# First-layer units: order of sums, copies and splits on VectorE and ScalarE in a fused attention and MoE kernel

**Profiler page.** One profiled execution on the slowest core, in us unless ns is written; L12 is line 12 of the kernel. 1 busy time (PEld: TensorE's weight loads), 2 busy tenths in 40 slices (PEclk: granted clock), 3 DMA queues, 4 the chain that ended last, 5 costly groups with the idle time before them and its releaser, 6 DMA issues.

```text
span 1107.3 us, 19940 instructions
## 1 busy us (share of the span) xinstructions
PE 1090.8 (99%) x6752; PEld 992.7 (90%) x6752; DVE 804.6 (73%) x1402; ACT 496.0 (45%) x1127; POOL 514.8 (46%) x546
## 2 busy tenths in 40 slices
PE   7999999999999999999999999999999999999999
PEld 5888999999996889989899899999899899898997
DVE  7999675547678887776866767667776767768664
ACT  5998665667674323443323323333233333333231
POOL 7999682215257334352542625335343443524420
PEclk9999999999999999999999999999999999999999
DMA  5443001021111110111111011110110201101002
GB/s 123 103 108 92 19 1 59 1 75 40 39 39 39 37 59 20 59 46 31 57 38 57 19 57 57 38 57 19 57 57 22 73 19 57 57 19 59 18 2 85
DMA packets 67706, 52.94 MB, mean 48 GB/s; under 512 B 32576, under 2 KB 56384, under 8 KB 67648
## 3 DMA queue, kind: packets, MB, share of 16 engines
q1 hardware_dynamic: 66448, 51.93, 15.8%
q10 hardware_dynamic: 1200, 0.27, 0.1%
HBM read 49.83 MB, written 2.36 MB: 47 GB/s over the span
## 4 chain that ended last, share of the span: by engine, by line
PE 90%; DVE 3%; POOL 2%; ACT 2%; issue 2%; SPq 0%; DMA 0%; POOLq 0%; DVEq 0%
PE ps_y L1824 37%; PE ps_h L1824 29%; PE ps_g L1824 14%; PE ps_o L1824 4%; PE ps_p L1869 2%; PE ps_s L1843 2%; DVE xal L1273 1%; PE ps_s L1824 0%; POOL w1c_l L764 0%; ACT h_work L1080 0%; DVE acc L1534 0%; POOL h L771 0%; ACT h_work L1078 0%; DVE zl L1273 0%; POOL w1c_l L781 0%
## 5 line engine op out<-in xcount | busy, mean ns | idle before, releaser
L771 POOL TENSOR_TENSOR h<-u,p 128x256 f32<-128x256 f32 (+1 forms) x72 | 64.0, 888 | 447.9 <-DVE u L1474 447.9
L1497 DVE SCALAR_TENSOR_TENSOR zl<-h,zh 128x256 fp32r<-128x256 f32 (+1 forms) x256 | 204.1, 815 | 6.6 <-ACT zh L1063 6.6
L1824 PE MATMUL ps_y<-w2c_h,zh 128*128 128x512 f32 x512 | 199.8, 390 | 0.0
L1824 PE MATMUL ps_y<-w2c_l,zh 128*128 128x512 f32 x512 | 199.2, 389 | 0.0
L1824 PE MATMUL ps_y<-w2c_h,zl 128*128 128x512 f32 x512 | 198.9, 388 | 0.0
L1063 ACT ACTIVATE zh<-h 128x256 fp32r<-128x256 f32 (+1 forms) x256 | 107.0, 441 | 136.4 <-POOL h L771 59.3
L865 ACT ACTIVATE s<-ps_h 128x256 f32<-128x256 f32 (+1 forms) x72 | 29.4, 408 | 291.3 <-PE ps_h L1824 291.3
L764 POOL TENSOR_TENSOR w1c_l<-ws,w1c_h 128x1024 fp32r<-128x1024 f32 x36 | 105.2, 2923 | 53.2 <-ACT w1c_h L865 53.2
L1824 PEld LDWEIGHTS ps_y<-w2c_h,zl 128*128 128x128 f32 x512 | 96.1, 188 | 20.1
L1824 PEld LDWEIGHTS ps_y<-w2c_h,zh 128*128 128x128 f32 x512 | 96.2, 188 | 19.0
L1824 PEld LDWEIGHTS ps_y<-w2c_l,zh 128*128 128x128 f32 x512 | 96.2, 188 | 18.4
(11 more groups left out here) (330 smaller groups left out, 3045.8 us busy)
## 6 DMA issues: line engine op xcount, KB each, us to landing
rc<-in_moe_w_dram SPq DMA_DIRECT2D x64, 512.0 KB, 3.6
q_nat<-in_q_dram SPq DMA_DIRECT2D x16, 128.0 KB, 2.5
v_nat<-in_v_dram SPq DMA_DIRECT2D x16, 128.0 KB, 2.4
raw<-in_moe_w_in_dram SPq DMA_DIRECT2D x8, 256.0 KB, 3.5
raw<-in_moe_w_out_dram SPq DMA_DIRECT2D x8, 256.0 KB, 3.6
rc<-in_moe_w_in_dram SPq DMA_DIRECT2D x4, 512.0 KB, 6.1
rc<-in_moe_w_out_dram SPq DMA_DIRECT2D x4, 512.0 KB, 4.4
out_dram<-acc SPq DMA_DIRECT2D x8, 256.0 KB, 2.0
```

The costliest lines, as they stand in the source:

```text
L771: pool.tensor_tensor(h22[:, 0:n], u3[:, 0:n], p5[:, 0:n], ALU.add).then_inc(h22_done, 1)
L1497: dve.scalar_tensor_tensor(out=z_place(u, quarter, 1), in0=rows[:, 0:n], scalar=0.0, in1=z_place(u, quarter, 0).bitcast(F32), op0=ALU.max, ...
L1824: last = pe.matmul(dst, a[x], b[y], start=start and i == 0, stop=stop and i == 2)
```

**Old kernel.**

| what | value |
|---|---|
| time, median of 3 (lowest to highest) | 1111.4 us (1111.05 to 1111.86) |
| the profiled execution's own time | 1109.47 us |
| its span in the profile | 1107.3 us |
| TensorE (PE) busy | 1090.8 us, 99% |
| VectorE (DVE) busy | 804.6 us, 73% |
| ScalarE (ACT) busy | 496.0 us, 45% |
| GpSimd (POOL) busy | 514.8 us, 46% |
| chain that ended last | PE 90%, DVE 3%, POOL 2%, ACT 2%, issue 2% |

**Task.**

```python
x = attn_out.transpose(0, 2, 1, 3).reshape(B * S, H * D)      # 1152 x 512
h = x @ w_in                                                  # 512 -> 2048
g = np.maximum(h, 0.0) + np.log1p(np.exp(-np.abs(h)))         # softplus
x = (g @ w_out).astype(np.float32)                            # the first layer's result, 1152 x 512
logits = x @ w_gate
...
for e in range(8):
    h = np.maximum(x @ w1[e], 0.0)                            # 512 -> 1024
    out += P[:, e:e + 1] * (h @ w2[e])
```

**Change tried.** Units 0 and 1: VectorE computes h11 and u3 of unit 1 between the softplus steps of unit 0 and not behind them. Unit 4: ScalarE copies p5 ahead of the second and third split of weights. (Two conditions on `u >= 2` are merged, which changes nothing.) At the start of the experts, ScalarE takes the third logits and s1 of unit 8 ahead of the token split 3; VectorE splits the tokens 1 behind unit 8's work, and the second weights of unit 8 behind its last sum, where both stood ahead of its first sum. VectorE's and ScalarE's instructions are the same in number and shape.

```diff
@@ ScalarE, first layer @@
                     if V not in (1, 4):
                         take_s1(V, v)
+                    if V == 4:
+                        take_p5(V, v)
                     if u >= 2:
                         weights_hi(s + 1, u % 2, 1)
-                    if u >= 2:
                         weights_hi(s + 1, u % 2, 2)
-                    if V != 1:
+                    if V not in (1, 4):
                         take_p5(V, v)
@@ ScalarE, start of the experts @@
             tokens_b(2)
-            tokens_b(3)
             copy_logits(2)
             take_s1(4 * SL, 0)
+            tokens_b(3)
             tokens_b(4)
             take_p5(4 * SL, 0)
@@ VectorE, unit_rest @@
                     if (V, step) in ((0, ("s", "12")), (3, ("l", "12"))):
                         sum_u2(V + 1, (v + 1) % 4)
+                    if (V, step) == (0, ("l", "22")):
+                        dve.wait_ge(e_lo, 1)
+                        result_11(1, 1)
+                    if (V, step) == (0, ("s", "21")):
+                        sum_u3(1, 1)
@@ VectorE, first layer @@
                         for x in XORDER[3:]:
                             tokens_a(x)
-                        weights2_lo(2 * s + 2, 0)
                         continue
...
-                    result_11(V, v)
-                    sum_u3(V, v)
+                    if V == 1:
+                        dve.wait_ge(e_lo, 4)
+                    else:
+                        result_11(V, v)
+                        sum_u3(V, v)
                     unit_sum(V, v, "11")
@@ VectorE, start of the experts @@
-            for x in range(2):
-                tokens_b(x)
+            tokens_b(0)
             sum_u2(4 * SL, 0)
...
             result_21(4 * SL, 0)
+            weights2_lo(2 * SL, 0)
             relu_lo(4 * SL, 0, "22")
             relu_lo(4 * SL, 0, "12")
             sum_u2(4 * SL + 1, 1)
             relu_lo(4 * SL, 0, "21")
+            tokens_b(1)
```

**Effect.** About level: a run takes 0.23% less time than it did.

| | kernel before | changed kernel |
|---|---|---|
| time, median of 9 (lowest to highest) | 1111.11 us (1109.85 to 1111.87) | 1108.32 us (1107.15 to 1109.69) |
| ratio, 95% interval | | 0.9977 (0.9967 to 0.9987) |
| span of the profiled execution | 1107.3 us | 1106.4 us |

The change won 2.8 us (1.4 to 3.7 by the interval) where 4.2 were predicted. The four waits that answer to the earlier trace rows are replaced by these. The view is the changed kernel's waits of TensorE from 150 us to the end (in total, times, longest).

A forecast was written before the change was run, and what follows sets the result against it. TensorE was taken to bound the kernel, so only its idle time can be won. Terms of 1.3, 0.1 and 2.8 us sum to 4.2 us, giving 1107.2 us, range 1105.2 to 1109.6.

The forecast's parts named there:

- Units 0 and 1: Unit 1's seventh product: early h11 ends its 1.7 us wait, output matmuls still need unit 0's last split; 1.3 us won.
- Unit 4's early p5: Unit 4's P3: the 1.0 us wait for p5 goes, but TensorE then waits for bank ps_g's drain; 0.1 us won.
- The start of the experts: Layer's end, unit 8: waits of 0.7 and 1.9 us go, a p5 wait comes, clock loss may be spared; 2.8 us won.
- The waits for s and for u2 of unit 8: Experts' start: earlier s1 removes 0.7 us, splits leaving the front of VectorE's first sum remove 1.9 us.
- The new wait for p5: Unit 8's P3 waits for p5 behind a token split that waits for GpSimd; 0.5 to 1.5 us.
- the way to the other side: Between units 8 and 9: weight and token split hold unit 9's products 3 us each, low clock longer; 1113.8 us, slower 0.03.
- The clock: Behind unit 8's old wait: twelve matmuls took 0.21 us instead of 0.12; a shorter wait may spare about 1.1 us.
- s1 ahead of a token split: Layer's end, ScalarE: s1 taken before a token split removes a TensorE wait of 0.7 us.

The follow-up runs named there:

- the last kernel: Changed kernel with unit 3's first drain, unit 8's p5, unit 9's u2 and h11 earlier, token split 1 later: 1103.57 us, ratio 0.9943 to kernel before.

**Why the prediction was right in direction and range, and too high in its sum.**

The prediction said 1107.2 us (1105.2 to 1109.6), 4.2 us below the 1111.4 us it started from. Timed side by side, the changed kernel took 1108.32 us and the kernel before 1111.11 us: 2.8 us won (1.4 to 3.7 by the interval). The main cause is twofold. 0.7 us come from unit 1's early h11 and u3. The rest, 1.4 us in one pair of traces, comes from the start of the experts, where TensorE waits as long as before, but in two waits that stand 5 us apart, behind which no trace shows its clock falling. That the time lies in the range is owed to the range's width as much as to the reasons: the sum left out a wait of 1.80 us.

**Units 0 and 1: 1.3 us predicted, 0.77 measured.** The mechanism was right: h11 no longer holds the seventh product, and the output matmuls wait for unit 0's last split instead. That wait was sized at 0.4 us and was 0.82. The step that missed is the one that took the split's old end for its new one. The early u3 of unit 1 lets GpSimd add h22 at once (0.97 us at 246.90), and beside it VectorE's two splits took 1.29 us instead of 0.99. With u3 alone put back they took 0.99 again and unit 2 started 0.30 us sooner, but unit 3 did not, because unit 2's u2 then stood behind a split of weights; so this part of the loss would not have been a gain in the end. The rest of the shortfall, 0.1 us, lies in the matmuls right behind the wait: the 24 output matmuls took 5.57 us to the next unit, 5.45 before.

**Unit 4's early p5: 0.1 us predicted, none measured.** Alone, it left the next unit's start where it was (60.16 us from unit 0's first matmul, 60.10 before), and the 1.03 us wait became one of 1.43 us for the drain of a PSUM bank, 6.7 us later. The reason given was right: the drain stood at the end of a chain (GpSimd's split of weights, its sum h22, the softplus on ScalarE, then VectorE's softplus sum). The drain itself needed none of that. With it alone moved ahead in VectorE's order, the wait went and 1.66 us were won.

**The start of the experts: 2.8 us predicted, 1.43 in the first pair of traces.** The parts of the sum were these. The waits for s and for u2 of unit 8 (0.73 and 1.90 us) did go. The new wait for p5, forecast at 0.5 to 1.5 us, was 1.02; GpSimd's sum ahead of it ended 0.4 us sooner, not one. The step that failed is that the sum put unit 9's wait for its u2 at nothing: it was 1.80 us. The prediction named a hold of unit 9's products only as the way to the other side, and laid it to the weight split and a token split. The token split stands behind that u2, and the weight split took 1.26 us. What held u2 were two splits of unit 8, 3.47 us together, because GpSimd's token sums ran beside them; with those sums cut to 8 of 320 columns the two took 0.79 us and the wait was gone. The trace of the kernel before showed it: there the same two took 3.11 us, u2 of unit 9 was done 13.3 us behind unit 8's first matmul, and its product P7 started 0.15 us later. A unit 9 that begins 3.2 us earlier had to wait for it. Start to start, the waits of the stretch cost 0.90 + 2.05 us before and 1.18 + 1.96 after, which is 0.2 us more.

**The clock, about 1.1 us that "may" be spared in the prediction, carries the gain there.** Before, behind the 1.90 us wait, P3 and P4 ran at the 1.2 GHz level (from P3's start to the transposes 2.65 us against 1.59), and the transposes behind them cost 0.3 us more. After, no matmul ran at half rate. This loss varied from trace to trace of the old VectorE order: from unit 8 to unit 10 four traces took 21.69, 21.95, 22.27 and 22.98 us, the mean 22.2 (a fifth, with ScalarE's order changed, 22.97), and the changed order 20.25 to 20.27 us in four. That gives 2.0 us, and with unit 1's 0.7 it would meet the 2.8 us timed. But all five profiled executions of the old order had the fall, and not all timed ones did. Of 35 executions of the kernel before, four had a mean granted clock of 0.998 or more, and their span was 1106.0 us; two of 12 with VectorE's part alone had 0.998, and 1106.1 us. So without the fall that part wins nothing. A clock of 0.995 or less had 27 of 71 executions with the old order and none of 21 with the new one. By mean spans VectorE's part wins 0.8 us and the whole change 1.7 (1106.2 against 1107.9 us), so 2.8 is rather on the high side. Which of the waits lets the clock fall is not settled by these runs.

**What did not matter.** ScalarE's part, s1 ahead of a token split, was counted at 0.7 us. VectorE's part alone gave the same 20.25 us from unit 8 to 10 as both. P3 cannot start before p5 is copied, 4.9 us behind unit 8's first matmul in either case, and s1's wait (0.7 us) only stood in front of that. Single parts timed alone had ratios of 0.9991 (0.9978 to 1.0003) for units 0 and 1 and 0.9996 (0.9987 to 1.0005) for VectorE's part at the experts' start, and unit 4's early p5 came out slower, 1.0011 (1.0002 to 1.0021), though its trace shows nothing lost up to unit 8. Multiplied with the fourth, 1.0002, they give 1.0000 and not the 0.9977 of the whole; how far that is the clock's chance stays open.

**What to carry to other kernels.**

When a wait is taken away, follow the engine to the next instruction whose data hangs on something else and ask what released that: here a wait of 1.0 us came back as one of 1.4 us 7 us later, and one of 1.7 us came back half, right behind the next product; at the first of them only the edit at the end of the chain (one drain in a hole of VectorE) paid. Do not price a VectorE instruction with two SBUF operands at its undisturbed time if GpSimd work may start beside it; in an order of in-order engines put what TensorE wants ahead of such instructions. And measure small changes from a fixed matmul to a fixed matmul: that told 0.3 us apart where spans of the same kernel differed by 2. Where the clock falls in some executions only, look at the granted clock of all timed ones before a few traces are taken for the mean.

**What the runs showed of the hardware.**

VectorE instructions that read two operands from SBUF and start while a GpSimd sum runs do not merely slow down beside it: in these traces they end 0.28 us behind it. The timeline of the last kernel, which has the change and four further moves, on the two engines:

```profile
350.69 1.75 POOL L739 TENSOR_TENSOR xbs<-acc 128x640 f32<-128x640 f32 x1
351.11 0.42 DVE L1480 TENSOR_TENSOR h<-ps_h,s 128x256 f32<-128x256 f32 x1
351.45 1.61 DVE L1498 SCALAR_TENSOR_TENSOR zl<-h,zh 128x256 fp32r<-128x256 f32 x2
353.10 0.42 DVE L1475 TENSOR_TENSOR u<-ps_g,u 128x256 f32<-128x256 f32 x1
```

The sum with one operand in PSUM takes its usual 0.42 us in the middle of GpSimd's 1.75 us. The two splits behind it, with h and zh both in SBUF, take 1.61 us instead of 0.8. The first of them ends at 352.72, 0.28 us behind GpSimd's end at 352.44. In the changed kernel the two splits beside two sums end at 354.39 and 356.07, and the sums at 354.11 and 355.79, again 0.28 us apart. The Trainium skill, in SBUF — State Buffer, section "SBUF: two separate sides", says that a VectorE instruction with two SBUF inputs and a GpSimd instruction that reads SBUF take turns on a shared port pair for a whole instruction, and that the loser waits fully. The traces agree, with 0.4 us becoming 1.8. They show the other side too: in the kernel with the two token sums cut, the first of them, of 16 elements, started 0.13 us behind VectorE's split of weights (1.25 us) and took 1.20 us; the second, which met only a split of 0.4 us, took 0.39.

TensorE's clock fell to its 1.2 GHz level behind waits of 0.73 and 1.90 us that had under 1 us of work between them, for 10 to 23 matmuls in traces of the same kernel. The mean granted clock from 351 to 358 us was 0.77 and 0.57 in two traces. It stayed at 2.4 GHz behind 1.02 and 1.80 us with over 5 us of work between them. It fell, for 13 matmuls, behind a 2.2 us wait with none over 0.4 us in the 5 us before it. The clock of the kernel before did not fall there in each execution: 4 of 35 had a mean clock of 0.998 or more over the whole span, which leaves room for the fall at the program's start alone.
